# One instruction block for three stages, register loads in one instruction, routing logits in fp16 parts

## The diff under test

Route, experts and dense become functions that return a part for each engine, and each engine runs the three parts one after the other in one block; their PSUM banks and semaphores are shared or kept to the end. Where a stage needed the end of the one before it, it now waits for a semaphore (`s_tiles`, `s_gate`, `s_tyl`). The shares of the experts (now two values each) are loaded into registers by one call for 16 values; the number of the tail is counted in a register. The tile in the logits is split into two fp16 parts (high by ScalarE, low by VectorE), four tiles form the moving operand of 512 columns, and the keys are stationary; the transposed logits are copied out and turned back by a small fp32 matmul that also adds the two parts of the keys. Of the first expert's pieces 2 to 6, GpSimd makes the low parts, from a source that ScalarE has scaled in place. Pieces 0 to 2 of expert 1 are no longer loaded in route. A third of the later sorted rows is gated by ScalarE. The last dense block goes through its last two steps row tile by row tile, with a store and a scatter behind each. In attention ScalarE squares a row from SBUF, not from PSUM.

```diff
     def high(self, act, e, j):
...
-        self.nc.scalar.activation(dst[0], src, ACT.Copy, scale=SC).then_inc(self.s_hi, 1)
+        last = self.nc.scalar.activation(dst[0], src, ACT.Copy, scale=SC)
+        if self.by_gpsimd(e, j):
+            last = self.nc.scalar.activation(src, src, ACT.Copy, scale=SC)
+        last.then_inc(self.s_hi, 1)
+
+    def low_by_gpsimd(self, pool, j):
+        pool.wait_ge(self.s_hi, j + 1)
+        src, dst = self.split(0, j)
+        self.nc.gpsimd.tensor_tensor(dst[1], src, dst[0], ALU.subtract).then_inc(self.s_pl, 1)
...
+def route(nc, ctx, sems, pers, weights, x_rows):
...
-            for t in range(NT):
-                if t + 4 < NT:
-                    turn_tile(t + 4)
-                logits(t)
+        for gr in range(GROUPS):
+            logits(gr)
+            turn_group(gr + 2)
+            if gr == 4:
+                pe.wait_ge(s_pool, 1)
+                turn_back(0, 4)
+        turn_back(1, GROUPS - 4)
...
+        def logits(gr):
+            pe.wait_ge(s_xl, GT * gr + GT)
+            rows = slice(LW * (gr % 4), LW * (gr % 4) + LW)
+            for c in range(DC):
+                for part in range(2):
+                    last = nc.tensor.matmul(lt_bank[gr // 4][rows, :], en_t[:, c, :], x_t[:, gr % 2, part, c, :],
+                                            start=c == part == 0, stop=c == DC - 1 and part == 1)
+            last.then_inc(s_lp, 1)
...
+        def high_of_tile(t):
+            act.wait_ge(s_xp, t + 1)
+            need(act, s_lp, t // GT - 1)
+            nc.scalar.activation(half_of_tile(t, 0), as_chunks(t_bank[t % 4][:, 0:DM]), ACT.Copy,
+                                 scale=SC).then_inc(s_xh, 1)
...
+        def low_of_tile(t):
+            dve.wait_ge(s_xh, t + 1)
+            nc.vector.scalar_tensor_tensor(out=half_of_tile(t, 1), in0=as_chunks(t_bank[t % 4][:, 0:DM]), scalar=SC,
+                                           in1=half_of_tile(t, 0), op0=ALU.mult, op1=ALU.subtract).then_inc(s_xl, 1)
...
+def experts(nc, ctx, sems, pers, weights, x_rows):
...
+        eng.wait_ge(s_tiles, 1)
+        _, loaded = nc.values_load_multi_w_load_instructions(
+            tiles[:].rearrange("p e k -> p (e k)"), engines=(eng.engine,), min_val=0, max_val=NTOK,
...
+        def last_block(blk):
...
+            for s in range(4):
+                for f in range(FC2 - 2, FC2):
+                    if s == 0:
+                        pe.wait_ge(s_gl, blk * FC2 + f + 1)
+                    last = add_to_rows(f, s)
+                last.then_inc(s_op, 1)
...
+        @block.vector
+        def _(dve):
+            r_vector(dve)
+            e_vector(dve)
+            d_vector(dve)
```

More of the change, by code:

```diff
@@ L842 @@
 FD = FF2 // E_N
-PRE = 12
 AHEAD = 4
@@ L892, in split, with by_gpsimd, ready @@
                 [self.wd2[:, a, 2 * e:2 * e + 2, :] for a in range(2)])
+    def by_gpsimd(self, e, j):
+        return e == 0 and 2 <= j < 7
+    def ready(self, eng, e, j):
+        if self.by_gpsimd(e, j):
+            eng.wait_ge(self.s_pl, j - 1)
+        else:
+            eng.wait_ge(self.s_lo, j + 1 if e == 0 and j < 2 else NPC * e + j - 4)
     def load(self, sp, e, j):
-        need(sp, self.s_lo, NPC * e + j - NSLOT + 1)
+        if NPC * e + j >= NSLOT:
+            self.ready(sp, *((e, j - NSLOT) if j >= NSLOT else (e - 1, j - NSLOT + NPC)))
         src, dst = self.piece(e, j)
@@ new lines, in experts, with sb, sem @@
+    HT = FC // 2 * TAIL
+    FIRST_TILES = -(-GROUP // P)
+    def sb(name, shape, dt=F32):
+        return ctx.enter_context(nc.sbuf_tensor(name, shape, dt))
+    def sem(name):
+        return sems.enter_context(nc.semaphore(name))
+    x_t = sb("xs_t", [P, 2, DC, COLS], F16)
+    prime = sb("prime", [P, 4])
+    h_32 = sb("h_32", [P, 2, GROUP])
+    h_hi = sb("h_hi", [P, 4, GROUP], F16)
+    h_lo = sb("h_lo", [P, 4, GROUP], F16)
+    t_32 = sb("t_32", [P, 2, HT])
+    t_hi = sb("t_hi", [P, 2, HT], F16)
@@ new lines, in experts, with shares @@
+    s_yl = sem("expert_out_ready")
+    s_thp = [sem(f"tail_hidden_in_psum{i}") for i in range(2)]
+    s_thh = [sem(f"tail_hidden_high_ready{i}") for i in range(2)]
+    s_thl = [sem(f"tail_hidden_ready{i}") for i in range(2)]
+    s_typ = sem("tail_out_in_psum")
+    s_tyh = sem("tail_out_high_ready")
+    def shares(eng):
+        eng.wait_ge(s_tiles, 1)
+        _, loaded = nc.values_load_multi_w_load_instructions(
+            tiles[:].rearrange("p e k -> p (e k)"), engines=(eng.engine,), min_val=0, max_val=NTOK,
+            skip_runtime_bounds_check_because="sums of ones over the tokens, and tails counted from them")
+        return [(loaded[2 * e].with_bounds(min_val=1, max_val=TAILS), loaded[2 * e + 1]) for e in range(E_N)]
@@ new lines, in over_experts, with tiles_within @@
+    def over_experts(eng, at, group, tail):
+        eng.reg_mov(done[eng], 0)
+        for e, (count, col) in enumerate(at):
+            group(e, col)
+            with eng.Fori(0, count) as i:
+                tail(e, eng.snap(done[eng], min_val=0, max_val=E_N * TAILS),
+                     (col + i * TAIL + GROUP).with_bounds(min_val=GROUP, max_val=COLS - TAIL))
+                eng.reg_add(done[eng], done[eng], 1)
+    def tiles_within(m):
+        return range(FIRST_TILES + (NT - FIRST_TILES) * m // FC, FIRST_TILES + (NT - FIRST_TILES) * (m + 1) // FC)
@@ new lines, in by_scalar, with gated_before, pieces_with, sync @@
+    def by_scalar(t):
+        return t >= FIRST_TILES and t % 3 == 0
+    def gated_before(t, scalar):
+        return sum(by_scalar(i) == scalar for i in range(t))
+    def pieces_with(e, m):
+        return [] if e == E_N else [m] if m < FC - 1 else [m, NPC - 1]
+    def sync(sp):
+        for q in range(NPC, E_N * NPC):
+            weights.load(sp, q // NPC, q % NPC)
+    def gpsimd(pool):
+        for t in range(AHEAD, NT):
+            gather(nc, pool, pers, x_rows, t)
+        pool.wait_ge(s_gate, 1)
+        nc.gpsimd.memset(x_t[:, :, :, NTOK:COLS], 0.0).then_inc(s_pad, 1)
@@ new lines, in tensor, with turn_tile, group, hidden @@
+    def tensor(pe):
+        at = shares(pe)
+        def turn_tile(t):
+            pe.wait_ge(s_gated[by_scalar(t)], gated_before(t, by_scalar(t)) + 1)
+            need(pe, s_tl, t - 2)
+            for c in range(DC):
+                last = nc.tensor.transpose(sort_bank[t % 3][:, P * c:P * c + P], xrows[:, t, P * c:P * c + P],
+                                           ident[:])
+            last.then_inc(s_tp, 1)
+        for t in range(FIRST_TILES):
+            turn_tile(t)
+        pe.wait_ge(s_tl, FIRST_TILES)
+        def group(e, col):
+            xs = [x_t[:, a, :, bass.ds(col, GROUP)] for a in range(2)]
+            par = e % 2
+            weights.ready(pe, e, NPC - 1 if e else 1)
+            if e == 0:
+                weights.ready(pe, 0, 6)
+            def hidden(m):
+                k = e * FC + m
+                need(pe, s_hh, k - 1)
+                for c in range(DC):
+                    for a, b in ((0, 0), (0, 1), (1, 0)):
+                        last = nc.tensor.matmul(h_bank[m % 2][:, 0:GROUP], we1[:, par, a, c, P * m:P * m + P],
+                                                xs[b][:, c, :], start=c == a == b == 0,
+                                                stop=c == DC - 1 and a == 1)
+                last.then_inc(s_hp, 1)
+            def output(m):
+                if m == 0:
+                    need(pe, s_yl, e * DC)
+                pe.wait_ge(s_hl, e * FC + m + 1)
+                for c in range(DC):
+                    for a, b in ((0, 0), (0, 1), (1, 0)):
+                        last = nc.tensor.matmul(y_bank[c][:, 0:GROUP], we2[:, par, a, m, P * c:P * c + P],
+                                                (h_lo if b else h_hi)[:, m % 4, :], start=m == a == b == 0,
+                                                stop=m == FC - 1 and a == 1)
+                    if m == FC - 1:
+                        last.then_inc(s_yp, 1)
+            for m in range(FC):
+                hidden(m)
+                if m >= 2:
+                    output(m - 2)
+                if e == 0:
+                    for t in tiles_within(m):
+                        turn_tile(t)
+            output(FC - 2)
+            output(FC - 1)
+            if e == 0:
+                pe.wait_ge(s_tl, NT)
+                pe.wait_ge(s_pad, 1)
+        def tail(e, g, col):
+            xs = [x_t[:, a, :, bass.ds(col, TAIL)] for a in range(2)]
+            par = e % 2
+            for hf in range(2):
+                pe.wait_ge(s_thh[hf], g + 1)
+                for m in range(4):
+                    f = slice(P * (4 * hf + m), P * (4 * hf + m) + P)
@@ L1503, in dense @@
-def dense(nc, pers, out):
-    perm, wd1, wd2 = pers["perm"], pers["wd1"], pers["wd2"]
+                last.then_inc(s_thp[hf], 1)
+            pe.wait_ge(s_tyl, g + 1)
+            for hf in range(2):
+                pe.wait_ge(s_thl[hf], g + 1)
+                for c in range(DC):
```

(198 more changed lines are left out.)

1087 lines of the change are left out of this document (431 added, 656 removed).

## The computation

```python
x = attn_out.transpose(0, 2, 1, 3).reshape(3072, 384)
# experts
logits = (x / (norm(x) + 1e-6)) @ (emb / (norm(emb) + 1e-6)).T / tau   # 3072 x 8
idx = argmax(logits, axis=1)
gate = softmax(logits)[arange(3072), idx]
for e in range(8):
    m = idx == e
    out[m] = gate[m, None] * (relu(x[m] @ w1[e]) @ w2[e])              # 384 -> 1024 -> 384
# dense
y = elu(out @ w_in) @ w_out                                            # 384 -> 2048 -> 384
```

## The kernel as it stood

| | |
|---|---|
| time, median of 3 runs | 1004.78 us (1004.18 to 1005.29) |
| the profiled execution's own time, its span | 1004.97 us, 1003.2 us |
| TensorE busy in 300 to 320, 320 to 340, 340 to 360, 360 to 380 us | 16.18, 20.00, 9.49, 2.10 us |
| granted clock in these four stretches | 0.65, 0.50, 0.50, 0.50 |
| granted clock in 380 to 400 and in 400 to 420 us | 0.72, 1.00 |
| VectorE, ScalarE busy in 400 to 420 us | 17.92, 14.07 us |

### Its profile

How to read it: one execution, slowest core, us unless ns; L and a number is a source line. 1 busy time by engine, 2 the same in 40 slices (tenths; PEclk the granted TensorE clock), 3 DMA queues, 4 the chain that set the end, 5 groups by cost and what they waited for, 6 DMA issues and landing times. The chain is left out here.

```text
span 1003.2 us, 27978 instructions
## 1 busy us (share of the span) xinstructions
PE 902.5 (90%) x11741; PEld 631.5 (63%) x11741; DVE 568.9 (57%) x984; ACT 551.9 (55%) x1049; POOL 252.1 (25%) x320
## 2 busy tenths in 40 slices
PE   3888889989978817999999999999999999999995
PEld 2777778878868815777776676555555555555553
DVE  7777777877754545756666623444444444444442
ACT  3677777777754304666666633545454454544542
POOL 6567677766541055000000000001010010100101
PEclk9999999999995557999999999999999999999998
DMA  8144445433215234355555300000000000000000
GB/s 311 40 137 141 124 125 148 144 109 108 67 26 165 63 118 141 90 159 158 159 158 158 96 2 1 1 1 32 1 17 16 1 31 0 16 16 0 32 1 32
DMA packets 38689, 78.84 MB, mean 79 GB/s; under 512 B 4392, under 2 KB 27056, under 8 KB 38576
## 3 DMA queue, kind: packets, MB, share of 16 engines
q1 hardware_dynamic: 35504, 67.76, 22.5%
q0 software_dynamic: 3072, 9.44, 2.9%
HBM read 67.74 MB, written 9.44 MB: 77 GB/s over the span
## 5 line engine op out<-in xcount | busy, mean ns | idle before, releaser
L1557 PE MATMUL bankH<-rows_or_y,wd 128*128 128x512 f16 (+1 forms) x864 | 201.8, 379 | 1.6 <-PEq L1243 1.6
L1569 PE MATMUL bankO<-wd,gd_hi 128*128 128x384 f16 x768 | 187.4, 326 | 0.6
L1557 PEld LDWEIGHTS bankH<-rows_or_y,wd 128*128 128x128 f16 x864 | 84.5, 98 | 93.5 <-issue 1.7
L1569 PE MATMUL bankO<-wd,gd_lo 128*128 128x384 f16 x384 | 125.2, 326 | 0.0
L1569 PEld LDWEIGHTS bankO<-wd,gd_hi 128*128 128x128 f16 x768 | 74.6, 98 | 62.1 <-DVE gd_lo L1631 2.8
L1654 POOL DMA_INDIRECT out<-o_rows,dest x24 | 25.5, 1062 | 346.8 <-POOLq L1652 341.3
L693 DVE CAST_PREDICATED merge<-pair_mask,bankA 128x512 f16<-128x512 uint16 x120 | 85.0, 708 | 40.4 <-PE bankA L400 39.3
L1624 DVE SCALAR_TENSOR_TENSOR gd<-hd_exp,hd 128x512 f32<-128x512 f32 x96 | 66.4, 692 | 66.8 <-ACT hd_exp L1594 66.8
L1631 DVE SCALAR_TENSOR_TENSOR gd_lo<-gd,gd_hi 128x512 f16<-128x512 f32 x96 | 66.4, 692 | 64.5 <-ACT gd_hi L1602 64.5
L1602 ACT ACTIVATE gd_hi<-gd 128x512 f16<-128x512 f32 x96 | 60.5, 630 | 69.0 <-DVE gd L1624 69.0
L1350 PE MATMUL bankM<-xs_t,we 128*128 x576 | 96.4, 317 | 1.2 <-DVE xs_t L1458 1.2
(11 more groups left out here) (214 smaller groups left out, 1688.6 us busy)
## 6 DMA issues: line engine op xcount, KB each, us to landing
kq_t<-in_kq_rows SPq DMA_DIRECT2D x24, 512.0 KB, 4.2
stage<-in_moe_w SPq DMA_DIRECT2D x24, 512.0 KB, 3.7
stage<-in_moe_w SPq DMA_DIRECT2D x32, 384.0 KB, 3.8
k_tok<-in_k_pad SPq DMA_DIRECT2D x24, 384.0 KB, 4.4
k_norm<-in_k_tok SPq DMA_DIRECT2D x24, 192.0 KB, 4.6
v_in<-in_v_tok SPq DMA_DIRECT2D x24, 192.0 KB, 4.3
x_rows<-rows_or_y SPq DMA_DIRECT2D x48, 96.0 KB, 3.9
stage<-in_moe_w_in SPq DMA_DIRECT2D x8, 384.0 KB, 3.7
```

The source lines that it names most:

```text
L1557: last = nc.tensor.matmul(h_bank[f % 4][:, :], wd1[:, a, c, P * f:P * f + P], y_t[:, b, c, bass.ds(blk * NB, NB)], start=c == a == b == 0, ...
L1569: last = nc.tensor.matmul(o_bank[s][:, 0:DM], (g_lo if a else g_hi)[:, f % 4, P * s:P * s + P], wd2[:, b, f, :], start=f == a == b == 0, s ...
```

## On the chip

Run time went down by 3.3%.

The changed kernel takes 972.97 us (median of 4 runs, 969.15 to 974.02), the kernel before 1005.03 us on the same chip: ratio 0.9674, 95% interval 0.9644 to 0.9703, a gain of 32 us. The profiled execution is the fastest of the four, 969.15 us; its trace is 36 us shorter than that of before.

What follows compares the result with a forecast made beforehand. It took TensorE as the routing loop's bound, mostly at 1.2 GHz, with ScalarE setting the pace at the high clock. Terms: -16 + 1 - 17 + 1.5 - 4 - 0.3 = -35, giving 969 us, range 957 to 981.

Steps and rivals of the forecast that it cites:

- 32 us for TensorE: Routing loop: TensorE's transposes and new logits at the low clock, 24 x 0.68 + 36 x 0.44; about 17 at the high one.
- routing loop, with the copy and turning back of the logits: Routing loop: 28 us taken after 43.7; 16 saved, of which copying and turning back the logits return 1.
- wait from the gates to the first gating: Between routing and experts: without the blocks' meeting and with one load, 17 of 18.8 us go.
- way to expert 0, and expert 0: Expert 0: closer behind the gathers, VectorE gets three more weight pieces and fewer rows to gate; 1.5 us charged.
- tails and experts 1 to 7, with the meeting with dense: Between experts and dense: their meeting is worth 0.3 us saved.
- end: Kernel's end: scatters behind each row tile cut last matmul to last scatter from 5.8 to about 2 us; 4 saved.
- The strongest rival: Routing to expert 0: load not cheaper, logits at low clock waiting for ScalarE, expert 0 starved; near 1007 us; slower 0.03.

## Looking back

### Why the prediction was right

The forecast was 969 us and a gain of 35 to 36, by two large parts of like size; measured were 972.97 us and a gain of 32. (Its own sum of -34.8 us gives 970, and half of its 32 us for TensorE is 16, not 17; nothing hangs on either.) Both parts were found where they were expected, and two causes carry the result: the register loads and the meeting of blocks between routing and experts are off the path, and the logits no longer hold TensorE in the routing loop. Term by term, in the two traces:

| term | forecast us | traces us |
|---|---|---|
| routing loop, with the copy and turning back of the logits | -15 | -20.1 |
| chain of small operations behind the loop, to the gates | none | +1.9 |
| wait from the gates to the first gating | -17 | -18.6 |
| way to expert 0, and expert 0 | +1.5 | +4.5 |
| tails and experts 1 to 7, with the meeting with dense | -0.3 | +0.3 |
| dense | none | +0.7 |
| end | -4 | -1.5 |
| attention | none | -3.2 |

**The wait between routing and experts was sized right.** In the kernel before, gates were ready at 362.85 us and the first sorted row was gated at 381.62: the meeting of the two blocks took 3.5 us (GpSimd came last, its drain at the end of the block lasted to 366.24 us behind four gathers), 24 register loads of 0.62 us each another 15.1. After the change this stretch is 0.22 us; one load of 16 values takes 1.30 us on TensorE, beside VectorE's gating. With the 16 values loaded one by one again the stretch was 10.3 us, of which expert 0 gave back 1.4 and the way to it 0.3, and the kernel took 976.9 us, by the medians 3.9 more. With the logits, the weight pieces and so the whole routing loop as before, at 44.65 us in both kernels, the kernel still took 983.4 us for 1003.8. These 20.4 us, 18.1 in the two traces, are this wait and the end, less some 2 us that come back on the way to expert 0. The meeting alone was not put back in any run; its 3.5 us are read from the trace.

**The form of the logits is worth 12 to 13 us of time.** The forecast had TensorE as the bound of the loop, 32 us by the low clock and about 22 by ScalarE at the high one, and took 28 for 44; measured were 24.6. The clock stayed at the high level almost throughout (0.94 in the mean, for 0.54 in the loop before). That ScalarE then sets the pace did not come out: TensorE was busy 22.2 us there, not 17, ScalarE 19.3, and with ScalarE at 17.1 us, where GpSimd's differences were put back on VectorE, the loop still took 23.8. The loop and the time, cut in the two ways that the change cuts the loop (a weight piece is the part of an expert's weights that ScalarE and VectorE split into high and low at a time):

| | new logits: loop (in an execution of), median | fp32 logits: loop (in an execution of), median |
|---|---|---|
| weight pieces as changed | 24.6 us (969.15), 972.97 us | 35.4 us (980.39), 986.21 us |
| twelve pieces in the loop, as before | 32.5 us (973.00), 971.24 us | 44.7 us (988.12), 983.44 us |

Read along the rows, the fp32 logits cost 13.2 and 12.2 us, and the intervals of the ratios do not overlap (0.9674 to 0.9824, 0.9680 to 0.9798). Read down the columns, the pieces change the median by -1.7 and -2.8 us, about as much as the scatter of the runs. The loops are 8 to 9 us longer down the columns, but the upper ones are from the fastest of four executions and the lower ones from the slowest, so they can't be set against the medians.

**The step that was mis-sized is what comes back behind the loop.** The forecast counted 15 us of the loop as gain and charged 1.5 us for expert 0. The loop gave 20, but a part of that is weight work that only changed its place, and with the pieces back in the loop the time did not grow. The three pieces more in expert 0 are one place: it took 33.8 us for 30.8, and with them back in the loop 30.7. Differences on GpSimd beside the chain that makes the places are the other: 13.25 us for 10.35, and 10.6 without them. That the loop gave 5 us more than forecast and some 5 more came back behind it is luck in the number.

**GpSimd's share was not in the forecast and did not help.** While GpSimd subtracts, VectorE's operations wait: one of 0.22 us took 1.47 and ended with GpSimd's, the three that make the place lanes (a comparison of 128x1024 each, on the way to the tokens' places) took 5.90 us for 4.46. These two make 2.7 of the chain's 2.9 us. With the differences back on VectorE the chain took 11.6 us for 13.3 and the kernel 967.2 us (ratio to before 0.9624, interval 0.9579 to 0.9670, against 0.9644 to 0.9703 with GpSimd): not slower. The Trainium skill's page "SBUF — State Buffer", section "SBUF: two separate sides", has it that VectorE, with two inputs from SBUF, and a GpSimd operation that reads SBUF share a port pair that one instruction locks until its end. The 1.47 us agree with that: the operation has two such inputs and ended 0.08 us after GpSimd's.

**The end was mis-sized: 4 us forecast, 1.5 measured.** The last scatter is issued 2.3 us after the last matmul, for 5.8 before, so 3.5 of the 4 came. But GpSimd's drain at the end of the block took 4.00 us for 2.02 and took 2.0 of them back. That is read from the two traces; no run took the drain alone.

**Attention, 3.2 us shorter in the first trace, is not a gain that can be shown.** With the squares of attention read from PSUM again the kernel took 973.7 us, and attention as changed ended anywhere from 296.8 to 299.9 us in six executions.

**The strongest rival did not come about.** It had a load that costs as much as those it replaces, a low clock in the logits and an expert 0 starved by its gathers. The load took 1.3 us beside other work and the clock stayed high. Rows of expert 0 do wait for their gathers, by up to 1.7 us, but with the twelve pieces back in the loop they waited by up to 1.6 and expert 0 took 30.7 us, as before the change; so the 3.0 us are not from the gathers alone.

### What to carry to other kernels

Look for gaps in the timeline in which the engine on the path shows no instruction (here VectorE from 363 to 381.6 us): register loads and the meetings of blocks lie there, and a wait put down to a DMA that landed long ago is such a gap. A matmul with few columns moving still loads a full set of weights: in the routing loop before, with 8 columns moving, weight loads were busy 42.8 of 44.7 us, after the change 14.3 of 24.6. So make the small matrix stationary where a split into half-precision parts allows it. When work is moved out of a bound loop, follow it to where it lands: only what is not done again on a path counts, and a forecast of the loop alone is not one of the time.

### What the runs showed of the hardware that was not expected

- GpSimd's drain at the end of the last block took 2.02 us in the kernel before, where that block had issued 24 scatters, and 4.00 us in all seven kernels with one block, which had issued 24 gathers and 24 scatters; behind attention, with no indirect DMA, it took 0.93 us. That the number of indirect DMAs is the cause was not tested.
- Loading 16 values in one instruction took 1.2 to 1.4 us; on VectorE a value by itself took 0.30 us for the load and 0.32 for what follows it before the next one.
- The same fp32 routing loop ran its first 14 us mostly at the 2.4 GHz level in one execution and at 1.2 GHz from its start in another: 35.4 against 44.7 us, though their weight pieces differed too.
- Where no GpSimd operation ran beside it, VectorE made a third of the place lanes in 1.21 us with lanes in fp16 and in 1.21 us with int32: the smaller type gave nothing there.
